# Scatters one unit late and a fifth weight slot in a routed two-layer kernel

### What does this kernel compute?

```python
x = attn_out.transpose(0, 2, 1, 3).reshape(B * S, H * D)        # 2304 x 512
# first layer
do = (x @ w_skip) > 0
logits = x[do] @ w_gate;  e_idx = argmax(logits);  gate = max softmax
out = x.copy()
out[do] = x[do] + gate * (relu(x[do] @ w1[e]) @ w2[e])          # by expert
# second layer, x = out
xn = x / (norm(x) + 1e-6);  en = emb / (norm(emb) + 1e-6)
logits = xn @ en.T / tau;  e_idx = argmax(logits);  gate = max softmax
out = gate * (relu(x @ w1[e]) @ w2[e])                          # by expert
```

### Which lines change?

Weights have five slots; the fifth lies over the SBUF region of `x`, and is filled once x has been stored, turned and squared. The tables of the second router move out of that region. In the first layer VectorE copies `yrow` to a buffer of its own, `yout`, and the scatters of x and of the logits both leave from there and from `lrow` one unit late, under the same row numbers (`past_ids`) and one semaphore; the last unit has its own small buffers. VectorE keeps the products before it folds the halves. ACT copies the turned y before it squares, and issues the store of the gates, which SyncE did before. TensorE reads an expert's bounds before it waits for the first gathered rows, and the loop over experts is written out in place of a loop on the engine.

```diff
-    NB = 4
+    NB = 5
-        w = sb("w", [P, NB, 2 * KC * F])
+        w = sb("w", [P, NB - 1, 2 * KC * F])
+        over_x = x[:, :, :].rearrange("p j c -> p (j c)")
+        homes = [w[:, n, :] for n in range(NB - 1)] + [over_x]
...
-            n, c, f = e % NB, KC // PARTS, FC // PARTS
+            n, c, f = (l * E + e) % NB, KC // PARTS, FC // PARTS
... SyncE
+            load_weights(sp, 0, NB - 2)
+            sp.wait_ge(x_stored, X_STORES)
+            sp.wait_ge(r_turned, G * KC)
+            sp.wait_ge(r_squared, J)
+            sp.wait_ge(rows_stored, LG_STORES)
             load_weights(sp, 0, NB - 1)
-                store_gates(l)
... POOL, in the loop over units
                         gather_next(u + 1)
-                        pool.wait_ge(this_set[l], u + 1)
-                        pool.wait_ge(y_kept[l], u + 2)
-                        take_waits(pool)
-                        scatter_rows(out if l else x_mid[:, :], (yrow if l else yrow_wide)[0:UNIT[l], :], this_ids[0:UNIT[l], :], y_stored[l], N if l else NP2)
                         if l == 0:
                             pool.wait_ge(z_kept, u + 2)
                             take_waits(pool)
-                            scatter_rows(lg_mid[:, :], lrow[0:UNIT[0], :], past_ids[0:UNIT[0], 0:1], z_stored, NP2)
+                            scatter_rows(x_mid[:, :], yout[0:UNIT[0], :], past_ids[0:UNIT[0], 0:1], rows_stored, NP2)
+                            scatter_rows(lg_mid[:, :], lrow[0:UNIT[0], :], past_ids[0:UNIT[0], 0:1], rows_stored, NP2)
... ACT
+                act.wait_ge(r_summed[l], 1)
+                act.dma_start(x_mid.rearrange("(j p) c -> p j c", p=P)[:, :, C:C + 2], gate_pairs[:, :, :]).then_inc(gates_stored, 16)
... VectorE, first layer
                     with dve.Fori(0, total) as u:
-                        nc.vector.tensor_copy(this_ids[half, :], ids[0][half, ds(u + 1, 1)]).then_inc(this_set[0], 1)
-                        dve.wait_ge(this_set[0], u + 1)
                         dve.wait_ge(x_shifted, u + 1)
                         dve.wait_ge(xrow_loaded[0], (u + 2) * 16)
                         nc.vector.tensor_copy(xnext[half, :], xrow[half, :]).then_inc(x_copied, 1)
+                        wait_products(u)
+                        dve.wait_ge(rows_stored, u * 32 + LG_STORES)
+                        nc.vector.tensor_copy(past_ids[half, :], ids[0][half, ds(u, 1)])
+                        nc.vector.tensor_copy(lrow[half, E:E + 1], yss[half, :])
+                        nc.vector.tensor_copy(yout[half, :], yrow_wide[half, :])
+                        nc.vector.tensor_copy(lrow[half, 0:E], z_ps).then_inc(z_kept, 1)
+                        fold_halves(u)
...
-                        keep_products(u)
                         dve.wait_ge(xrow_loaded[0], (u + 3) * 16)
                         nc.vector.tensor_copy(next_ids[:, :], ids[0][:, ds(u + 4, 1)]).then_inc(next_set[0], 1)
-                        dve.wait_ge(y_stored[0], (u + 1) * 16)
-                    keep_products(total)
+                    wait_products(total)
+                    nc.vector.tensor_copy(lrow_last[half, E:E + 1], yss[half, :])
+                    nc.vector.tensor_copy(lrow_last[half, 0:E], z_ps).then_inc(z_kept, 1)
... TensorE
                 pe.wait_ge(tab_ready[l], 1)
+                first, end = units_of(0)
                 pe.wait_ge(ids_ready[l], 1)
...
-                with pe.Fori(0, E // NB) as half:
-                    for n in range(NB):
...
+                for e in range(E):
+                    if e:
+                        first, end = units_of(e)
+                    with pe.Fori(first, end) as u:
```

More of the change, by code:

```diff
@@ L85, in attention_and_two_routed_ffns @@
         x = sb("x", [P, J, C])
-        w = sb("w", [P, NB, 2 * KC * F])
-        w1_sb = [w[:, n, 0:KC * F].rearrange("p (c f) -> p c f", c=KC) for n in range(NB)]
-        w2_sb = [w[:, n, KC * F:2 * KC * F].rearrange("p (c f) -> p c f", c=FC) for n in range(NB)]
+        w = sb("w", [P, NB - 1, 2 * KC * F])
+        over_x = x[:, :, :].rearrange("p j c -> p (j c)")
+        homes = [w[:, n, :] for n in range(NB - 1)] + [over_x]
+        w1_sb = [homes[n][:, 0:KC * F].rearrange("p (c f) -> p c f", c=KC) for n in range(NB)]
+        w2_sb = [homes[n][:, KC * F:2 * KC * F].rearrange("p (c f) -> p c f", c=FC) for n in range(NB)]
         free = [0]
@@ L95, in in_w @@
             assert free[0] <= 2 * KC * F
-            return w[:, NB - 1, free[0] - width:free[0]]
+            return w[:, NB - 2, free[0] - width:free[0]]
         raw = [[in_w(NT * 2 * D).rearrange("p (i c) -> p i c", i=NT) for _ in range(3)] for _ in range(2)]
@@ L167, in attention_and_two_routed_ffns @@
         ids = [sb(f"ids{n}", [P, MAXUS[n] + 3], u32) for n in range(2)]
-        blocks1 = sb("blocks1", [P, MAXU])
+        id_blocks = sb("id_blocks", [P, max(MAXUS)])
+        lrow_last = sb("lrow_last", [P, E + 1])
+        past_last = sb("past_last", [P, 1], u32)
         gates1 = sb("gates1", [P, 2])
@@ L185, in attention_and_two_routed_ffns @@
         at0 = RW + (KC + FC) * U
-        y_high = pr[0:UNIT[0], at0:at0 + C]
-        blocks = [pr[:, at0 + C + MAXUS[0] + 1:at0 + C + 2 * MAXUS[0] + 1], blocks1[:, :]]
+        y_high = pr[0:P // 2, at0:at0 + C]
         yrow = flat[:, 0:C]
         yrow_wide = flat[:, 0:RW]
-        xres = flat[:, RW:2 * RW]
-        xnext = flat[:, 2 * RW:3 * RW]
+        yout = flat[:, RW:2 * RW]
+        xres = flat[:, 2 * RW:3 * RW]
         t_flat = t_both[:, :, :, :, :].rearrange("p t i h d -> p (t i h d)")
@@ L194, in attention_and_two_routed_ffns @@
         lgT = t_flat[:, 0:2 * C].rearrange("p (a n) -> p a n", a=2)
-        at1 = at0 + C + 2 * MAXUS[0] + 1
+        at1 = at0 + C
+        xnext = pr[:, at1:at1 + RW]
         ones = pr[:, at1:at1 + P]
         lgr = pr[:, at1 + P:at1 + P + J * EW].rearrange("p (j e) -> p j e", j=J)
-        yT = t_flat[:, 0:C].rearrange("p (c n) -> p c n", c=KC)
-        ysq = t_flat[:, C:2 * C]
-        over_x = x[:, :, :].rearrange("p j c -> p (j c)")
+        yT = t_flat[:, 0:KC * UNIT[0]].rearrange("p (c n) -> p c n", c=KC)
+        ysq = t_flat[:, 2 * P:2 * P + C]
         def half_words(t, at, j, n):
@@ L209, in attention_and_two_routed_ffns @@
         for l in range(2):
-            home = [t_flat, flat, flat] if l == 0 else [over_x] * 3
+            home = [t_flat, t_flat, flat] if l == 0 else [t_flat, flat, flat]
             ends_at = 0
@@ L213, in attention_and_two_routed_ffns @@
                 if n and home[n] is not home[n - 1]:
-                    ends_at = 0
+                    ends_at = RW if l else 0
                 table, ends_at = half_words(home[n], ends_at, J, width)
@@ L250, in attention_and_two_routed_ffns @@
         hT0_ps = [pS[:, 1024:1024 + 2 * P], pT_ps[1][:, 0:2 * P]]
-        waits_taken = {nc.tensor.engine: sem("pe_waits_taken"), nc.gpsimd.engine: sem("pool_waits_taken"),
-                       nc.sync.engine: sem("sp_waits_taken")}
+        waits_taken = {nc.tensor.engine: sem("pe_waits_taken"), nc.gpsimd.engine: sem("pool_waits_taken")}
         pool_chain = sem("pool_chain")
@@ L336, in attention_and_two_routed_ffns @@
         x_shifted = sem("x_shifted")
-        y_stored = [sem(f"y_stored{n}") for n in range(2)]
+        y_stored = sem("y_stored")
         next_set = [sem(f"next_set{n}") for n in range(2)]
-        this_set = [sem(f"this_set{n}") for n in range(2)]
+        this_set = sem("this_set")
+        last_named = sem("last_named")
         y_turned = sem("y_turned")
@@ L345, in attention_and_two_routed_ffns @@
         z_kept = sem("z_kept")
-        z_stored = sem("z_stored")
+        rows_stored = sem("rows_stored")
         NS = NT - 1
@@ L417, in attention_and_two_routed_ffns @@
         PARTS = 4
-        FIRST_PARTS = (NB - 1) * PARTS
+        FIRST_PARTS = (NB - 2) * PARTS
         X_STORES = NP // 2 * 16
@@ L512, in load_products @@
                 total = sp.value_load(tab[0][0:1, E:E + 1], min_val=E, max_val=MAXUS[0] - 1)
-                sp.wait_ge(z_stored, total * 16 + 16 + LG_STORES)
+                sp.wait_ge(rows_stored, total * 32 + 32 + LG_STORES)
                 sp.dma_start(lg2[:, :, :], lg_mid.rearrange("(j p) c -> p j c", p=P)).then_inc(lg2_loaded, 16)
@@ L518, in _ @@
             sp.wait_ge(valued, 2 * NP)
+            load_weights(sp, 0, NB - 2)
[3 more added lines that the diff above has]
+            sp.wait_ge(rows_stored, LG_STORES)
             load_weights(sp, 0, NB - 1)
-            def store_gates(l):
-                sp.wait_ge(r_summed[l], 1)
-                sp.dma_start(x_mid.rearrange("(j p) c -> p j c", p=P)[:, :, C:C + 2], gate_pairs[:, :, :]).then_inc(gates_stored, 16)
             for l in range(2):
[L526 to L529, removed]
-                store_gates(l)
                 sp.wait_ge(tab_ready[l], 1)
@@ L623, in _ @@
                 else:
-                    pool.wait_ge(y_stored[0], total * 16)
```

(83 more changed lines are left out.)

### What did one profiled run look like?

One profiled execution on the slowest core, in us unless ns is written; L12 is line 12 of the kernel. 1 busy time (PEld: TensorE's weight loads), 2 busy tenths in 40 slices (PEclk: granted clock), 3 DMA queues, 4 the chain that ended last, 5 costly groups with the idle time before them and its releaser, 6 DMA issues.

```text
span 760.5 us, 13800 instructions
## 1 busy us (share of the span) xinstructions
PE 684.1 (90%) x4974; PEld 484.4 (64%) x4975; DVE 253.4 (33%) x755; ACT 261.9 (34%) x713; POOL 139.8 (18%) x139
## 2 busy tenths in 40 slices
PE   6999999999998939889871699999999999999993
PEld 3666666766766626655541576776776776776771
DVE  4667667666765651222125201000100100100100
ACT  4766666676673462322231011111111111111110
POOL 4121222222210011321220111111111111111111
PEclk9999999999998958999895599999999999999998
DMA  6456566566321613899467111100288601011000
GB/s 127 112 146 159 145 181 161 149 173 167 115 63 43 214 7 131 320 390 381 151 227 226 31 33 37 41 28 28 77 324 321 239 28 34 22 41 35 27 28 13
DMA packets 108921, 98.36 MB, mean 129 GB/s; under 512 B 76568, under 2 KB 81704, under 8 KB 108880
## 3 DMA queue, kind: packets, MB, share of 16 engines
q1 hardware_dynamic: 102240, 86.94, 36.2%
q0 software_dynamic: 5152, 10.58, 4.6%
q10 hardware_dynamic: 1488, 0.30, 0.2%
HBM read 89.82 MB, written 12.48 MB: 135 GB/s over the span
## 4 chain that ended last, share of the span: by engine, by line
PE 81%; DMA 9%; DVE 4%; issue 2%; ACT 2%; POOLq 0%; DVEq 0%; ACTq 0%; POOL 0%
PE out_ps L1414 19%; PE pS L1401 16%; PE out_ps L1249 7%; PE ring L1222 6%; PE pS L1188 6%; PE ring L1401 5%; PE out_ps L1445 4%; DMA probs<-x_mid,next_ids 4%; PE pS L1208 2%; PE ring L1260 2%; PE ring L1372 2%; DMA x_mid<-pT,this_ids 2%; PE pS L1425 2%; PE ring L1169 1%; DMA x_mid<-gate_pairs 1%
## 5 line engine op out<-in xcount | busy, mean ns | idle before, releaser
L1414 PE MATMUL out_ps<-w,probs 128*128 128x512 f32 x352 | 154.7, 592 | 0.0
L1401 PEld LDWEIGHTS pS<-probs,w 128*128 128x128 f32 x1056 | 123.7, 195 | 11.5 <-issue 10.0
L1401 PE MATMUL pS<-probs,w 128*128 128x128 f32 x1056 | 124.0, 278 | 1.0 <-ACT probs L766 1.0
L1414 PEld LDWEIGHTS out_ps<-w,probs 128*128 128x128 f32 x352 | 65.2, 190 | 73.7 <-issue 73.7
L802 ACT ACTIVATE probs<-pS 128x256 f32<-128x256 f32 x66 | 25.4, 385 | 236.0 <-PE pS L1401 236.0
L692 ACT COPY pT<-ring 128x384 f32<-128x384 f32 (+2 forms) x128 | 58.1, 494 | 71.3 <-PE ring L1222 70.5
L1144 DVE TENSOR_SCALAR pT<-out_ps,this_gate 128x512 f32<-128x512 f32 x22 | 16.5, 751 | 185.7 <-PE out_ps L1414 185.7
L611 POOL DMA_INDIRECT probs<-x_mid,next_ids x34 | 34.9, 1025 | 189.6 <-PE ring L1372 142.9
L716 ACT ACTIVATE probs<-pS,nmax 128x128 f32<-128x128 f32 (+3 forms) x128 | 66.3, 533 | 3.8 <-DVE nmax L918 2.7
L918 DVE TENSOR_REDUCE nmax<-pS 128x2 f32<-128x256 f32 (+1 forms) x64 | 51.3, 822 | 45.0 <-PE pS L1196 34.9
L1249 PE MATMUL out_ps<-pT,w 128*64 128x128 f32 (+3 forms) x896 | 60.6, 271 | 0.8 <-DVE w L909 0.8
(11 more groups left out here) (220 smaller groups left out, 756.0 us busy)
## 6 DMA issues: line engine op xcount, KB each, us to landing
w<-in_moe_w_dram SPq DMA_DIRECT2D x128, 512.0 KB, 7.5
x_mid<-x SPq DMA_DIRECT2D x8, 640.0 KB, 5.9
w<-in_q_dram SPq DMA_DIRECT2D x32, 128.0 KB, 2.4
w<-in_v_dram SPq DMA_DIRECT2D x32, 128.0 KB, 2.5
w<-in_k_dram SPq DMA_DIRECT2D x30, 128.0 KB, 2.5
probs<-x_mid,next_ids POOLq DMA_INDIRECT x34, 3.4
w<-in_q_dram SPq DMA_DIRECT2D x16, 32.0 KB, 2.6
w<-in_v_dram SPq DMA_DIRECT2D x16, 32.0 KB, 2.4
```

Of the source, the lines that this page charges most:

```text
L1401: last = nc.tensor.matmul(h_ps[f // 2][:, f % 2 * U:(f % 2 + 1) * U], w1_sb[n][:, c, f * P:(f + 1) * P], xT[:, c, :], start=c == 0, stop=c ...
L1414: last = nc.tensor.matmul(y_ps[:, :], hT[:, f, :], w2_sb[n][:, f, :], start=f == 0, stop=f == FC - 1)
```

### How long did it take before?

| | before |
|---|---|
| median of 3 runs | 757.13 us (755.55 to 757.68) |
| profiled execution, its own time | 762.22 us |
| its span | 760.5 us |
| PE busy | 684.1 us (90%) |
| DVE, ACT, POOL busy | 253.4, 261.9, 139.8 us |
| mean granted clock | 0.944 of full speed |

### Did it help?

The kernel now needs 2.2% less time.

The changed kernel took 740.47 us (740.07 to 741.29, 4 runs) against 757.4 us: a ratio of 0.9782, 95% interval 0.9768 to 0.9797. Its profiled execution took 740.07 us. About 5 us of the differences between these two profiles therefore belong to that one execution.

The account below looks back on a forecast made before the run. The first expert layer was taken as bound by a circle of waits, not TensorE's work. Terms 10.8 + 2 + 2 + 1.5 + 1.3 - 1.5, about 16 us saved, gave 741 us, range 733 to 751.

Parts of the forecast that it names:

- Most of the 10.8 us of gather waits come back: First expert layer: with VectorE off the scatter of x, TensorE regains most of 10.8 us waited for gathers in five units.
- Some 2 us of matmuls at a lowered clock: First expert layer: matmuls that ran at a lowered clock after the gather waits give back some 2 us.
- About 2 us of the 3.9 us wait for the last y: End of the first layer: TensorE's 3.9 us wait for the last fold, held back by a scatter, shrinks about 2 us.
- 1.5 us of the wait for a scatter of logits behind it: End of the first layer: the last products' 2.01 us wait for a scatter of logits gives back 1.5 us.
- 1.3 us of the 1.8 us before the first unit, by reading the bounds ahead: Before the first layer's first unit: reading bounds ahead gives back 1.3 us of 1.8 us.
- 1.5 us lost to transfers that meet the weight loads earlier: Set against the gain: 1.5 us lost because transfers now meet weight loads one slot earlier.
- The second layer stays: Second expert layer: bound by TensorE, so it should stay as it is.
- The strongest way to slower, a circle that closes through two scatters longer than a unit: First layer: scatters squeezed by weight loads land later than 8.95 us; over 11 us a unit, 762 us; slower 0.08.

### Why was the prediction right?

The forecast was 741 us, and the kernel took 740.5 us. **The main cause is a wait that left a circle of waits, in which the gathers stood behind the scatters.** Before, VectorE ended each unit of the first layer by waiting for the scatter of x. Only after that did it copy the next gathered row aside, which frees that row's buffer for the next gather. So the gathers stood behind the scatters, and TensorE ran short of rows. When this one wait was put back into the changed kernel, with every other part of the change left in, the kernel took 757.4 us, a ratio of 0.9985 (0.9965 to 1.0006) to the kernel before, against 0.9782 without it. TensorE then waited 12.8 us for gathers; it waits 1.0 us in the changed kernel and 10.8 us in the one before. The first layer took 105.3 us with the wait and 91.7 us without: 11.8 us of these 13.6 are waits for gathers, 1.7 us are matmuls.

That the total came within 1 us is in part luck: the forecast had 1.6 us too much for the last y and 1.5 us for a loss that was not seen, and these cancel, while the runs give no one size for the clock's part.

The forecast's steps, in its order:

- *Most of the 10.8 us of gather waits come back:* right. They fell by 9.8 us, and nine units of ten now take the 8.95 us that TensorE needs.
- *Some 2 us of matmuls at a lowered clock:* right in kind, but no single size is shown. Between the two profiled executions the layer's matmuls took 6.2 us less (96.87 to 90.70 us, granted clock 0.93 to 0.99). In the one before, two of the five waits for gathers were followed by slow matmuls: the stretch from turning the gathered rows to the next unit took 7.03 and 7.94 us, at a mean granted clock of 0.76 and 0.66, where 5.38 us at 1.00 is usual. That is 4.2 us, twice the forecast's figure. The rest of the 6.2 us lies mostly in the first unit. With the wait put back only one of five stalled units was slow so, and the layer's matmuls took 92.41 us at 0.97, 1.7 us more than in the changed kernel; with the fifth slot alone put into the kernel before they took 96.92 us at 0.93. Why some waits are followed by it and others are not stays open: in the kernel with the wait put back it came after one of 2.4 us and not after one of 3.4 us.
- *About 2 us of the 3.9 us wait for the last y:* mis-sized. Only 0.4 us came back; 3.5 us are left. The forecast took the keeping of the products, now ahead of the fold, to lie beside the path, since a unit's y is wanted only some 5 us into the next unit. After the last unit TensorE wants y at once. There VectorE waited for the logits' scatter of the unit before, which had left at 368.55 us and let VectorE go on at 375.49 us, while TensorE had ended its products at 374.1 us; VectorE follows that end by some 0.3 us in the other units, so by this reckoning the scatter cost 1.1 us here. The copies ahead of the fold (375.49 to 376.03 us) cost 0.5 us more. So the scatter did not leave this path altogether. The step missed that being one unit late gives slack only while there is a next unit to hide in.
- *1.5 us of the wait for a scatter of logits behind it:* about right, 1.9 us. VectorE no longer waits there for the scatter, and from the turning of the last y to the load of the logits it took 404.23 - 396.65 = 7.6 us before and 383.33 - 377.60 = 5.7 us after. The whole tail fell from 11.5 to 9.2 us.
- *1.3 us of the 1.8 us before the first unit, by reading the bounds ahead:* the wait did fall by 1.3 us (to 0.5 us), but with the bounds read late again it was 1.0 us, so by these single traces the read ahead accounts for 0.5 us of it. The kernel took 741.4 us then, a ratio of 0.9782 as with the read ahead. The other 0.8 us was not isolated; in the kernel before with the fifth slot, and with it the loop over experts written out, the wait was 1.4 us.
- *1.5 us lost to transfers that meet the weight loads earlier:* not seen. In the changed kernel 1.0 us of gather waits is all that is left. With four weight slots in place of five the layer took 91.9 us against 91.7 us, and the kernel 0.9798 (0.9767 to 0.9829) of the one before.
- *The second layer stays:* right, 332.1 and 331.5 us.
- *The strongest way to slower, a circle that closes through two scatters longer than a unit:* it did not close. Of VectorE's ten waits before the products only two ended on a scatter, 12.6 us of waiting that lay beside TensorE's work but for the 1.1 us above.

The fifth slot, the other large part of the change, is no cause of the gain. Put into the kernel before by itself (with the loop over experts written out, which it needs, and the tables of the second router moved), it took 762.2 us, a ratio of 1.0053 (1.0024 to 1.0081). The expert layers of the trace before show no wait of TensorE for a weight, so there was nothing for the slot to give.

VectorE's main waits in the first layer, before, then after (total, times, longest):

```profile
DVE this_ids L1109 <- DMA x_mid<-pT,this_ids: 35.7, 9, 8.0
DVE probs L1117 <- ACT probs L796: 26.7, 7, 7.7
DVE next_ids L1131 <- DMA probs<-x_mid,next_ids: 17.6, 7, 4.6
```

```profile
DVE past_ids L1113 <- PE pS L1402: 44.8, 8, 5.7
DVE past_ids L1113 <- DMA lg_mid<-lrow,past_ids: 12.6, 2, 6.9
```

VectorE still waits for most of the layer, and 12.6 us of that for a scatter. What counts is what it waits for, and what stands behind it: the scatter now has a unit's time to land, and the rest is mostly for TensorE itself.

### What carries over to other kernels?

A wait for a store at the end of a loop costs what stands behind it in that engine's program. When a copy that frees a load's buffer stands there, store and load run one after the other. Give the store its own buffer, let it leave an iteration late, and wait where the buffer is written again. Look at the last iteration by itself: here lateness hid nothing there, and a scatter still cost 1.1 us.

### What did the runs show of the hardware?

The scatters themselves became no faster. The DMA issues of 280 to 400 us, before, then after (times, median us from issue to landing):

```profile
x_mid<-pT,this_ids POOLq DMA_INDIRECT x10, 5.5
lg_mid<-lrow,past_ids POOLq DMA_INDIRECT x10, 5.2
```

```profile
x_mid<-pT,past_ids POOLq DMA_INDIRECT x10, 5.8
lg_mid<-lrow,past_ids POOLq DMA_INDIRECT x10, 5.2
...
x_mid<-pT,past_last POOLq DMA_INDIRECT x1, 2.2
lg_mid<-lrow_last,past_last POOLq DMA_INDIRECT x1, 1.9
```

The last two, which left after the weight load had ended (the DMA engines were 20% and 3% busy while they ran), landed in 2.2 and 1.9 us; the ten of the loop, most of them beside weight loads, took 5.8 and 5.2 us in the median. A scatter of 36 bytes a row was about as slow as one of 2 KB a row.

The store of the gates, moved from SyncE to ScalarE, landed no sooner to speak of. The chain of waits has it before, and then after:

```profile
412.40 9.56 DMA x_mid<-gate_pairs
```

```profile
391.51 9.11 DMA x_mid<-gate_pairs
```

The Trainium skill, "DMA: Bandwidth & Descriptors", section "Issuing engines are not separate DMA queues", says that transfers started by the scalar, sync and gpsimd engines all run on the same 16 DMA engines and interleave, whichever engine started them. By that rule the move should give the transfer no bandwidth of its own, and the trace agrees: 9.56 and 9.11 us, each beside a weight load (DMA share 0.77 and 0.81).
